# A fused attention and mixture-of-experts kernel: the first two attention steps written ahead of a run-time check, and one subtraction moved behind an eviction

## Chip, cores and metric

One core of one Trainium2 chip. The metric is the device time of one execution in microseconds (us), lower is better. A core has TensorE (PE in the rows; PEld is its weight load), VectorE (DVE), ScalarE (ACT), GpSimd (POOL) and SyncE (SP), which run side by side, each through its own list of instructions, and wait for one another on semaphores. SP issues most of the DMA transfers; POOL issues those whose rows are found by index.

## What is computed

The reference, cut to its core. All values are float32.

```python
# q, k, v: 4 batches x 8 heads x 768 positions x 64;  n_global = 8, n_local = 96
scores = scale * q @ k.T
keep = is_global | is_local                 # key < n_global, or 0 <= rel < n_local
scores = scores - slope[h] * dist           # dist = rel, or n_local for far global keys
a = softmax(where(keep, scores, -1e9))
x = (a @ v) as 3072 rows of 512
# first mixture: rows with x @ w_skip > 0 go to their best of 8 experts
y = gate * (relu(x @ w1[e]) @ w2[e]);  x = x + y      # 512 -> 1024 -> 512
# second: dense
out = (sigmoid(x @ w_gate) * (x @ w_val)) @ w_out      # 512 -> 1536 -> 512
```

## The kernel before, in words

The order of the work is written by hand: each engine has one function that lists its instructions, and waits on counting semaphores tie them together. There is no scheduler.

**Attention.** A step is one block of 128 query rows of two heads; `STEPS` is 24 a batch, 96 in all. Two steps make a pair `m`. As long as `n_global` and `n_local` are small, a query block needs only 256 keys (128 for the first block of a sequence). For one pair, in order: `scores(m)` on TensorE (8 passes, from the loaded tile `raw`), `lowest_of(b, s)` on VectorE for each step (adds the position bias, takes the minimum; signals `low_done`), `exp_of(b, s)` on ScalarE (signals `exp_done`), `prob_transposes` on TensorE (signals `pt_done`), `pt_evac` on ScalarE, `values(m)` on TensorE, then a scaling on VectorE. TensorE runs ahead by one pair: `scores(m + 1)` is written in front of the transposes of pair `m - 1`, and `scores(2)` waits for `low_done` 2, that is for both steps of pair 0. `keep_busy(n)` issues `n` products of an identity matrix that nobody reads.

**The check.** If `n_global` is over 32 or `n_local` is out of range, a slow general path ("wide") has to run first. VectorE works the flag out (`wide_f`, `wide_i`) and signals `wide_known`. Every engine then calls `wide(eng)`:

```python
            eng.wait_ge(wide_known, 1)
            return eng.value_load(wide_i[0:1, 0:1], min_val=0, max_val=1)
```

It reads the flag into a register and branches over the body of the general path, which these inputs do not take. On TensorE, VectorE and ScalarE this check stands in front of the first attention step. The biases of the first two heads come from `first_bias(0)` (key block of the diagonal) and `window_bias(0)` (two key blocks), which signal `bias_done`.

**Experts.** Rows are sorted into slots of 256 rows; `slot` counts them over all experts, and with these inputs there are eight. For each slot TensorE makes hidden = rows x w1, then results = hidden x w2 in two halves of 128 rows: half `t = 0` ends with `g2_half`, then come the transposes of the next slot's rows (`slot_transposes`, `st_done`), then half `t = 1`, which ends with `g2_done`. Values are split into a high and a low part for precision: ScalarE makes the high part of the next slot's rows (`sTh`, signals `sT_hi`), VectorE the low part (`low_of_rows(slot + 1)`: `sTl`). VectorE also adds the gated results to the rows (`rrow`, signals `y_done` for each half), and POOL scatters each half into the tensor `mixed` (`y_scattered`). The last expert has beside this the first two weight groups of the next stage to prepare (`first_weights`, `sums_of`, `low_of_weights`). After its last slot there is no further slot; the transposes, the high part and the low part of "the next rows" are made there all the same, of rows that nobody uses.

**Dense stage.** SP's `load_x(0)` reads the first 1,024 rows of `mixed` back as four tiles `xq`. It waits for the scatter of half `t = 0` of the last slot alone; what half `t = 1` adds is put in by a product with `delta_h`, `delta_l` in `first_fill`. TensorE begins the stage with 8 products that nobody reads (L2122) and then `first_fill`, which waits for `xq`.

## Time and profile before

| | |
|---|---|
| median of 3 runs | 968.38 us (967.86 to 969.16) |
| profiled execution, whole | 968.62 us |
| its span in the trace | 966.9 us |
| TensorE busy | 953.5 us, 99% of the span |
| VectorE, ScalarE, GpSimd busy | 654.4, 512.2, 205.9 us |
| chain of work that ended last | 94% on TensorE |

The rows below are of the profiled execution; times in them count from the start of its span, which leaves 1.7 us of the execution outside. A busy TensorE is not one at its peak: the ends of matmuls are modelled, and matmuls overlap. In a timeline row the first number is the start, the second the length, and the brackets say how long the engine was idle before it and who ended that.

### The profile page before, as it was taken

What the parts mean: (1) busy time and instruction counts of PE and PEld (TensorE: products, weight loads), DVE (VectorE), ACT (ScalarE), POOL (GpSimd) and SP (SyncE); (2) the same over time, 40 slices, a digit from 0 to 9 for tenths busy, and PEclk for the clock granted to TensorE, in tenths of its full rate; (3) what the DMA queues carried; (4) which work ended last, traced back from release to release, by engine and by line L of the source; (5) the groups of instructions that cost most, each with busy time, mean ns of one, the idle gap of its engine ahead of it and who ended that gap; (6) DMA issues with size and microseconds to landing.
All of it is one profiled execution on the core that took longest, in us unless ns stands there. A gap on an engine that the chain in (4) does not pass through costs nothing.

```text
span 966.9 us, 16872 instructions
## 1 busy us (share of the span) xinstructions
PE 953.5 (99%) x5648; PEld 799.6 (83%) x5649; DVE 654.4 (68%) x1522; ACT 512.2 (53%) x1086; POOL 205.9 (21%) x229
## 2 busy tenths in 40 slices
PE   8999999999999999899999999999999999999998
PEld 6777778798899999788888888888888888888887
DVE  6887877765666266497777766677777847766653
ACT  5888888444444144364445554444455634445443
POOL 2405142731211111203223000223220012232100
PEclk9999999999999999999999999999999999999999
DMA  7677675689877265342211243512122432120242
GB/s 262 251 295 270 253 266 190 249 293 331 285 249 249 65 239 196 119 140 91 66 45 55 78 137 124 174 44 66 44 66 89 132 128 66 44 66 12 83 138 95
DMA packets 59660, 146.14 MB, mean 151 GB/s; under 512 B 6336, under 2 KB 12480, under 8 KB 59584
## 3 DMA queue, kind: packets, MB, share of 16 engines
q1 hardware_dynamic: 52624, 120.92, 37.2%
q0 software_dynamic: 6960, 24.27, 7.2%
q8 instruction: 40, 0.66, 0.3%
q14 instruction: 36, 0.29, 0.1%
HBM read 116.77 MB, written 28.40 MB: 150 GB/s over the span
## 4 chain that ended last, share of the span: by engine, by line
PE 94%; DMA 2%; DVE 2%; ACT 1%; issue 1%; POOL 0%; ACTq 0%; DVEq 0%; POOLq 0%; SPq 0%
PE bank L2026 34%; PE bank L1772 13%; PE bank L1773 13%; PE bank L1774 13%; PE bank L1788 5%; PE bank L1798 5%; PE bank L1814 5%; PE bank L1828 2%; DMA wraw<-in_w_dram 1%; PE bank L1954 1%; PE bank L2016 1%; PE bank L1766 1%; PE bank L1939 1%; DVE w1l L1295 1%; ACT w1h L1602 0%
## 5 line engine op out<-in xcount | busy, mean ns | idle before, releaser
L2026 PE MATMUL bank<-xh,ws_h 128*128 128x512 f32 x490 | 190.6, 389 | 0.0
L2026 PE MATMUL bank<-xl,ws_h 128*128 128x512 f32 x490 | 190.6, 389 | 0.0
L2026 PE MATMUL bank<-xh,ws_l 128*128 128x512 f32 x490 | 190.6, 389 | 0.0
L845 POOL TENSOR_TENSOR p<-p,p 128x512 f32<-128x512 f32 x35 | 46.3, 1324 | 387.5 <-DVE p L1405 387.5
L1772 PE MATMUL bank<-woh,hh 128*128 128x512 f32 x288 | 112.8, 392 | 0.0
L1774 PE MATMUL bank<-woh,hl 128*128 128x512 f32 x288 | 112.1, 389 | 0.0
L1773 PE MATMUL bank<-wol,hh 128*128 128x512 f32 x288 | 112.1, 389 | 0.0
L2026 PEld LDWEIGHTS bank<-xh,ws_h 128*128 128x128 f32 x490 | 92.0, 188 | 19.1
L2026 PEld LDWEIGHTS bank<-xl,ws_h 128*128 128x128 f32 x490 | 92.0, 188 | 19.1
L2026 PEld LDWEIGHTS bank<-xh,ws_l 128*128 128x128 f32 x490 | 92.0, 188 | 19.1
L1512 ACT ACTIVATE prob<-score,lowest 128x256 f32<-128x256 f32 (+1 forms) x192 | 91.3, 481 | 7.4 <-DVE lowest L998 7.4
L1772 PE MATMUL bank<-sTh,w1h 128*128 128x256 f32 x288 | 80.7, 280 | 0.4 <-DVE sTl L1224 0.4
L1773 PE MATMUL bank<-sTl,w1h 128*128 128x256 f32 x288 | 80.5, 279 | 0.0
L1774 PE MATMUL bank<-sTh,w1l 128*128 128x256 f32 x288 | 80.4, 279 | 0.0
L1379 DVE TENSOR_TENSOR hl<-hid,hh 128x512 fp32r<-128x512 f32 x72 | 49.6, 689 | 44.6 <-ACT hh L1672 44.6
L1672 ACT ACTIVATE hh<-hid 128x512 fp32r<-128x512 f32 x72 | 45.2, 628 | 52.3 <-PE bank L1774 49.9
L1562 ACT ACTIVATE hTh<-bank 128x512 fp32r<-128x512 f32 x36 | 21.4, 595 | 92.2 <-PE bank L1774 91.7
L998 DVE CUSTOM_DVE_ANT_0 score<-bank,bias_win 128x256 f32<-128x256 f32 x160 | 60.0, 421 | 7.4 <-issue 5.7
L1522 ACT ACTIVATE probT<-bank 128x512 f32<-128x512 f32 (+1 forms) x96 | 51.0, 560 | 25.2 <-PE bank L1798 24.4
L1774 PEld LDWEIGHTS bank<-woh,hl 128*128 128x128 f32 x288 | 54.1, 188 | 11.3
L1772 PEld LDWEIGHTS bank<-woh,hh 128*128 128x128 f32 x288 | 54.1, 188 | 11.3 <-issue 0.4
L1773 PEld LDWEIGHTS bank<-wol,hh 128*128 128x128 f32 x288 | 54.1, 188 | 10.8
(266 smaller groups left out, 2004.9 us busy)
## 6 DMA issues: line engine op xcount, KB each, us to landing
wraw<-in_w_dram SPq DMA_DIRECT2D x64, 512.0 KB, 5.5
graw<-in_w_gated_dram SPq DMA_DIRECT2D x36, 512.0 KB, 3.6
woraw<-in_w_out_dram SPq DMA_DIRECT2D x72, 256.0 KB, 2.6
raw<-in_qk_dram SPq DMA_DIRECT2D x48, 336.0 KB, 6.5
vs<-in_own_prev_dram SPq DMA_DIRECT2D x16, 768.0 KB, 5.0
mixed<-xs SPq DMA_DIRECT2D x12, 512.0 KB, 3.2
xq<-mixed SPq DMA_DIRECT2D x12, 512.0 KB, 6.2
out_dram<-ostage SPq DMA_DIRECT2D x22, 256.0 KB, 2.0
```

The costliest lines, as they stand in the source:

```text
L845: pool.tensor_tensor(p7[:], p7[:], p1[:], ALU.add).then_inc(u3_done, 1)
L998: ins = dve.tensor_tensor_reduce(out=score[s % 2][:, t, lo:hi], in0=sp_bank[s % 4][t][:, lo:hi], in1=bias, scale=-HD ** -0.5, scalar=3e38, ...
L1379: dve.tensor_tensor(hl[u % 3][:], hid[:, c, h * HALF:(h + 1) * HALF], hh[u % 3][:].bitcast(f32), ALU.subtract).then_inc(hl_done, 1)
L1512: ins = act.activation(prob[s % 2][:, t, lo:hi], score[s % 2][:, t, lo:hi], ACT.Exp, bias=lowest[:, s % 2, t:t + 1], scale=-1.0, accum_out ...
L1522: act.activation(probT[n % 2][:, :, lo:2, :], pt_bank[n % 2][:].rearrange("p (t w c) -> p t w c", t=2, w=2)[:, :, lo:2, :], ACT.Copy).then ...
L1772: pe.matmul(dst, a_hi, b_hi, start=start, stop=False)
L1773: pe.matmul(dst, a_hi, b_lo, start=False, stop=False)
L1774: return pe.matmul(dst, a_lo, b_hi, start=False, stop=stop)
L1788: ins = pe.matmul(sp_bank[s % 4][t][:, lo:hi], both[half, i * P:(i + 1) * P], both[half, end - (hi - lo):end], start=True, stop=True)
L1798: ins = pe.transpose(pt_bank[n % 2][:, (2 * t + w) * P:(2 * t + w + 1) * P], prob[n % 2][:, t, w * P:(w + 1) * P], ident[:])
L1814: ins = pe.matmul(o_bank[t * HD:(t + 1) * HD, i * P:(i + 1) * P], vs[pr % 2][:, 1 - w, t, qi, :], probT[i][:, t, w, :], start=(w == 1 or q ...
L2026: ins = pe.matmul(bank, w[:, a + k], x[:, q, k], start=(first and k == 0 and i == 0), stop=(k == 1 and i == 2), skip_group_check=not first)
```

## The change

Two edits that touch different ends of the program.

First, on TensorE, VectorE and ScalarE the work of pair 0 up to the exponentials stands ahead of the check, and `keep_busy(9)` at the start is `keep_busy(4)`. VectorE's setup is ordered anew: the three comparisons for the flag come first, and the cast that makes the flag known stands behind the 384-wide `near`.

Second, in the slots of the last expert (`results_first`) VectorE evicts half `t = 0` before it makes the low part of the next rows.

```diff
+            dve.tensor_scalar(wide_f[:, 0:1], n_glob, float(GLOB), None, ALU.is_gt)
+            dve.tensor_scalar(wide_f[:, 1:2], n_loc, float(PREV + 1), None, ALU.is_gt)
+            dve.tensor_scalar(wide_f[:, 2:3], n_loc, 1.0, None, ALU.is_lt)
             dve.tensor_scalar(dist[:], near[:], n_loc, BIG, ALU.is_ge, ALU.mult)
             link(dve.tensor_scalar(away[:], away[:], n_glob, BIG, ALU.is_ge, ALU.mult))
-
-            dve.tensor_scalar(wide_f[:, 0:1], n_glob, float(GLOB), None, ALU.is_gt)
-            dve.tensor_scalar(wide_f[:, 1:2], n_loc, float(PREV + 1), None, ALU.is_gt)
-            link(dve.tensor_scalar(wide_f[:, 2:3], n_loc, 1.0, None, ALU.is_lt))
-            link(dve.tensor_reduce(wide_f[:, 3:4], wide_f[:, 0:3], AX.X, ALU.max))
+            dve.tensor_reduce(wide_f[:, 3:4], wide_f[:, 0:3], AX.X, ALU.max)
+            link(dve.tensor_tensor(near[:], near[:], dist[:], ALU.max))
             dve.tensor_copy(wide_i[:], wide_f[:, 3:4]).then_inc(wide_known, 1)
-
-            link(dve.tensor_tensor(near[:], near[:], dist[:], ALU.max))
             link(dve.scalar_tensor_tensor(dist[:], away[:], n_loc, near[:], ALU.max, ALU.min))
...
             first_bias(0)
+            dve.wait_ge(bias_done, 1)
+            lowest_of(0, 0)
+            window_bias(0)
+            dve.wait_ge(bias_done, 2)
+            lowest_of(0, 1)
 
             is_wide = wide(dve)
...
-            def slot_work(slot, pieces):
+            def slot_work(slot, pieces, results_first):
...
-                low_of_rows(slot + 1)
+                if not results_first:
+                    low_of_rows(slot + 1)
                 dve.wait_ge(rrow_in, 16 * slot + 16)
                 alone(dve)
                 dve.tensor_copy(dest[:], rrow[:, :, DM + 1])
                 for t in range(2):
+                    if t and results_first:
+                        low_of_rows(slot + 1)
                     if t and pieces == first_weights:
                         low_of_weights(1)
...
+            for i in range(2):
+                exp_of(0, i)
+            is_wide = wide(act)
...
                     for i in range(2):
-                        exp_of(b, 2 * g + i)
+                        if m:
+                            exp_of(b, 2 * g + i)
...
-            keep_busy(9)
+            keep_busy(4)
...
+            scores(0)
+            keep_busy(4)
             is_wide = wide(pe)
             with pe.If(is_wide > 0):
-                pe.wait_ge(bias_done, 1)
+                pe.wait_ge(low_done, 2)
...
-                    if m == 0:
-                        scores(0)
-                        keep_busy(4)
```

How it stands on ScalarE at the start of the program; `TENSOR_LOAD wide_i` is the check, `prob<-score` the exponentials of `exp_of`, `probT<-bank` the `pt_evac`. Before:

```order
L1496 ACTIVATE act_one<-ident 128x1 [waits ident_ready]
L461 TENSOR_LOAD wide_i [waits wide_known]
L461 ISA x2
L1498 COMPARE_AND_BRANCH
...
L1512 ACTIVATE prob_135,sums<-score_133,lowest 128x128 [waits low_done]
L1512 ACTIVATE prob_135,sums<-score_133,lowest 128x128
L1512 ACTIVATE prob_136,sums<-score_134,lowest 128x256 [waits low_done]
L1512 ACTIVATE prob_136,sums<-score_134,lowest 128x256
L1522 ACTIVATE probT_137<-bank 128x2x128 [waits pt_done]
```

and with the change:

```order
L1502 ACTIVATE act_one<-ident 128x1 [waits ident_ready]
L1510 ACTIVATE prob_135,sums<-score_133,lowest 128x128 [waits low_done]
L1510 ACTIVATE prob_135,sums<-score_133,lowest 128x128
L1510 ACTIVATE prob_136,sums<-score_134,lowest 128x256 [waits low_done]
L1510 ACTIVATE prob_136,sums<-score_134,lowest 128x256
L461 TENSOR_LOAD wide_i [waits wide_known]
L461 ISA x2
L1518 COMPARE_AND_BRANCH
...
L1530 ACTIVATE probT_137<-bank 128x2x128 [waits pt_done]
```

The check, which stood ahead of the four exponentials, stands between them and the first `pt_evac`.

On TensorE at the same place (`bank<-ident` is `keep_busy`, `bank<-raw` the scores). Before:

```order
L1766 MATMUL bank<-ident 128x128 x8
L461 TENSOR_LOAD wide_i [waits wide_known]
...
L1788 MATMUL bank<-raw_126 128x128 [waits raw_in0]
L1788 MATMUL bank<-raw_126 128x128
L1788 MATMUL bank<-raw_126 128x256 x2
L1766 MATMUL bank<-ident 128x128 x4
L1788 MATMUL bank<-raw_127 128x256 [waits raw_in1]
```

and with the change:

```order
L1775 MATMUL bank<-ident 128x128 x3
L1797 MATMUL bank<-raw_126 128x128 [waits raw_in0]
L1797 MATMUL bank<-raw_126 128x128
L1797 MATMUL bank<-raw_126 128x256 x2
L1775 MATMUL bank<-ident 128x128 x4
L461 TENSOR_LOAD wide_i [waits wide_known]
...
L1797 MATMUL bank<-raw_127 128x256 [waits raw_in1]
```

`scores(0)` and the four fillers behind it moved ahead of the check, and five fillers in front of them are gone.

On VectorE at the end of the last expert's first slot (`wsum` is `sums_of(1)`, `sTl` the low part of the next rows, `dest` the row numbers for the scatter, `rrow` the evictions, `ws_l` is `low_of_weights(1)`). Before:

```order
L1264 TENSOR_TENSOR wsum<-graw_201,wsum 128x256 [waits sum_chain]
L1223 REGISTER_ALU
L1224 TENSOR_TENSOR sTl<-bank,sTh 128x1024 [waits sT_hi]
L1239 ISA
L1241 CAST dest<-rrow 128x2 [waits rrow_in]
L1245 REGISTER_ALU
L1247 SCALAR_TENSOR_TENSOR rrow<-bank,rrow 128x512 [waits g2_half]
L1270 TENSOR_TENSOR ws_l_168<-graw_201,ws_h_166 128x512 [waits sum_chain,gw_hi]
```

and with the change:

```order
L1269 TENSOR_TENSOR wsum<-graw_201,wsum 128x256 [waits sum_chain]
L1242 ISA
L1244 CAST dest<-rrow 128x2 [waits rrow_in]
L1250 REGISTER_ALU
L1252 SCALAR_TENSOR_TENSOR rrow<-bank,rrow 128x512 [waits g2_half]
L1225 REGISTER_ALU
L1226 TENSOR_TENSOR sTl<-bank,sTh 128x1024 [waits sT_hi]
L1275 TENSOR_TENSOR ws_l_168<-graw_201,ws_h_166 128x512 [waits sum_chain,gw_hi]
```

The subtraction into `sTl` moved from in front of `dest` to behind the first eviction.

## Rows read from the trace of the kernel before

**Rows 1.** Page, chain that ended last: shares of the span by engine.

```profile
PE 94%; DMA 2%; DVE 2%; ACT 1%; issue 1%; POOL 0%; ACTq 0%; DVEq 0%; POOLq 0%; SPq 0%
```

**Rows 2.** Busy time by stretch: PE, PEld, DVE, ACT, POOL, granted clock, DMA share, GB/s.

```profile
60.00:170.00 110.00, 110.00 (x1087) 86.93 (x1084) 85.62 (x441) 92.42 (x317) 37.12 (x53) 1.00 0.72 258
256.00:398.00 142.00, 142.00 (x925) 128.16 (x925) 78.91 (x94) 56.57 (x69) 25.32 (x29) 1.00 0.59 203
```

**Rows 3.** Timeline, VectorE, from the flag to both minima of pair 0.

```profile
6.11 0.15 DVE L883 TENSOR_REDUCE wide_f<-wide_f 128x1 f32<-128x3 f32 x1
6.30 0.15 DVE L884 CAST wide_i<-wide_f 128x1 int32<-128x1 f32 x1
6.37 0.55 DVE L886 TENSOR_TENSOR near<-near,dist 128x384 f32<-128x384 f32 x1
...
7.61 0.66 DVE L890 SCALAR_TENSOR_TENSOR bias<-dist 128x128 f32<-128x128 f32 x2
...
9.32 0.29 DVE L998 CUSTOM_DVE_ANT_0 score<-bank,bias 128x128 f32<-128x128 f32 x1 [1.05 <-PE bank L1788]
...
10.73 0.42 DVE L998 CUSTOM_DVE_ANT_0 score<-bank,bias_win 128x256 f32<-128x256 f32 x1 [0.22 <-DVE bias_win L890]
...
11.43 0.08 DVE L998 DVE_READ_ACCUMULATOR2_ANT lowest<- 128x1 f32 x1
```

**Rows 4.** Timeline, TensorE, ScalarE and GpSimd over the same start.

```profile
3.12 4.21 PE L1766 MATMUL bank<-ident 128*128 128x128 f32 x18 [3.12 <-POOL ident L669]
...
7.54 1.11 POOL L680 COPY turner<-ident 128x128 f32<-128x128 f32 x4 [4.48 <-issue]
...
7.65 0.93 PE L1788 MATMUL bank<-raw 64*128 64x128 f32 x8 [0.32 <-issue]
...
9.60 1.13 PE L1788 MATMUL bank<-raw 64*128 64x256 f32 x8
...
11.75 1.13 PE L1788 MATMUL bank<-raw 64*128 64x256 f32 x8
...
12.45 0.19 ACT L1512 ACTIVATION_READ_ACCUMULATOR prob<-score,lowest 128x1 f32 x1
...
13.29 1.03 ACT L1522 ACTIVATE probT<-bank 128x256 f32<-128x256 f32 x2 [0.65 <-PE bank L1798]
...
14.37 0.42 PEld L1814 LDWEIGHTS bank<-probT,vs 128*64 128x64 f32 x8 [0.36 <-ACT probT L1522]
```

**Rows 5.** DMA issues from 1.5 to 1.9 us: KB, us to landing.

```profile
raw<-in_qk_dram SPq DMA_DIRECT2D x1, 336.0 KB, 3.8
```

**Rows 6.** Timeline, VectorE, at a boundary between two experts.

```profile
247.30 0.69 DVE L1231 SCALAR_TENSOR_TENSOR hTl<-bank,hTh 128x512 fp32r<-128x512 f32 x1 [0.51 <-issue]
```

**Rows 7.** Timeline, VectorE, end of the last expert.

```profile
398.24 0.43 DVE L1264 TENSOR_TENSOR wsum<-graw,wsum 128x256 f32<-128x256 f32 x1
399.26 1.23 DVE L1224 TENSOR_TENSOR sTl<-bank,sTh 128x1024 fp32r<-128x1024 f32 x1 [0.59 <-ACT sTh L1557]
400.40 0.16 DVE L1241 CAST dest<-rrow 128x2 int32<-128x2 f32 x1
400.47 0.75 DVE L1247 SCALAR_TENSOR_TENSOR rrow<-bank,rrow 128x512 f32<-128x512 f32 x1
...
403.86 0.75 DVE L1247 SCALAR_TENSOR_TENSOR rrow<-bank,rrow 128x512 f32<-128x512 f32 x1 [0.57 <-PE bank L1774]
405.46 0.75 DVE L1468 SCALAR_TENSOR_TENSOR wol<-bank,rrow,wol 128x512 fp32r<-128x512 f32 x1 [0.85 <-ACT wol L1738]
```

**Rows 8.** Timelines of GpSimd, SyncE and TensorE, each from its own: scatter, load, unread products, first fill.

```profile
402.04 1.08 POOL L820 DMA_INDIRECT mixed<-rrow,dest  x1 [8.35 <-DVE rrow L1247]
...
404.98 2.03 SPq L607 DMA_DIRECT2D xq<-mixed  x4
...
403.53 2.03 PE L2122 MATMUL bank<-w2h,hTh 128*128 128x512 f32 x8
408.96 0.66 PE L2079 MATMUL bank<-ident,xq 128*128 128x128 f32 x4 [3.40 <-DMA xq<-mixed]
```

More of the change, by code:

```diff
@@ L900, in window_bias, with lowest_of @@
                 ins.then_inc(bias_done, 1)
-            first_bias(0)
+            def lowest_of(b, s):
+                qi, pr = s % NQ, s // NQ
+                lo, hi = windows(qi)
+                n = STEPS * b + s
+                dve.wait_ge(s_done, n // 2 * 2 + 2)
+                if n >= 2:
+                    dve.wait_ge(exp_done, n - 1)
+                alone(dve)
+                for t in range(2):
+                    h = 2 * pr + t
+                    bias = bias_0[:, h, :] if qi == 0 else bias_win[:, h, :]
+                    ins = dve.tensor_tensor_reduce(out=score[s % 2][:, t, lo:hi], in0=sp_bank[s % 4][t][:, lo:hi],
+                                                   in1=bias, scale=-HD ** -0.5, scalar=3e38, op0=ALU.add, op1=ALU.min,
+                                                   accum_out=lowest[:, s % 2, t:t + 1])
+                ins.then_inc(low_done, 1)
+            first_bias(0)
+            dve.wait_ge(bias_done, 1)
[3 more added lines that the diff above has]
+            lowest_of(0, 1)
             is_wide = wide(dve)
@@ L984, in _ @@
                                       wide_logit[:, bass.ds(t, 1), :], ALU.add).then_inc(wide_o_done, 1)
-            def lowest_of(b, s):
-                qi, pr = s % NQ, s // NQ
-                lo, hi = windows(qi)
-                n = STEPS * b + s
-                dve.wait_ge(s_done, n // 2 * 2 + 2)
-                if n >= 2:
-                    dve.wait_ge(exp_done, n - 1)
-                alone(dve)
-                for t in range(2):
-                    h = 2 * pr + t
-                    bias = bias_0[:, h, :] if qi == 0 else bias_win[:, h, :]
-                    ins = dve.tensor_tensor_reduce(out=score[s % 2][:, t, lo:hi], in0=sp_bank[s % 4][t][:, lo:hi],
-                                                   in1=bias, scale=-HD ** -0.5, scalar=3e38, op0=ALU.add, op1=ALU.min,
-                                                   accum_out=lowest[:, s % 2, t:t + 1])
-                ins.then_inc(low_done, 1)
             def take_parts(m):
@@ L1295, in piece @@
                     dve.tensor_tensor(lo, wraw[j % 4][:], hi.bitcast(f32), ALU.subtract).then_inc(w_lo, 1)
-                slot_work(gone, first_weights if isinstance(e, int) and e == NE - 1 else piece)
+                last = isinstance(e, int) and e == NE - 1
+                slot_work(gone, first_weights if last else piece, last)
                 with dve.If(n > 1):
                     with dve.Fori(1, n) as t:
-                        slot_work(gone + t, None)
+                        slot_work(gone + t, None, last)
             dve.wait_ge(first_n_done, 1)
@@ L1496, in _ @@
             act.activation(act_one[:, 0:1], ident[:, 0:1], ACT.Exp)
-            is_wide = wide(act)
-            with act.If(is_wide > 0):
-                with act.Fori(0, HEADS * NQ) as u:
-                    act.wait_ge(wide_low_done, u + 1)
-                    alone(act)
-                    act.activation(w_score[:], w_score[:], ACT.Exp, bias=w_low[:], scale=1.0,
-                                   accum_out=w_sum[:]).then_inc(wide_exp_done, 1)
             def exp_of(b, s):
@@ L1515, in exp_of @@
                 ins.then_inc(exp_done, 1)
+            for i in range(2):
+                exp_of(0, i)
+            is_wide = wide(act)
+            with act.If(is_wide > 0):
+                with act.Fori(0, HEADS * NQ) as u:
+                    act.wait_ge(wide_low_done, u + 1)
+                    alone(act)
+                    act.activation(w_score[:], w_score[:], ACT.Exp, bias=w_low[:], scale=1.0,
+                                   accum_out=w_sum[:]).then_inc(wide_exp_done, 1)
             def pt_evac(n):
```

7 lines of the change are left out of this document (3 added, 4 removed).

## Prediction, written before the changed kernel had run

> **What bounds the kernel now.** I read the chain that ended last first: 94% of it lies on TensorE [rows 1]. The table by stretch then says how firmly: from 60 to 170 us, in the middle of attention, TensorE is busy 110.00 us of 110.00, and from 256 to 398 us, in the experts, 142.00 of 142.00 [rows 2]. No other engine comes near: ScalarE has 92.42 in the first stretch, VectorE 78.91 of 142.00 in the second. So in those stretches nothing can be gained by moving work of other engines, and a time that is won or lost ahead of them is handed on whole: TensorE simply starts its unbroken row of matmuls earlier or later. The transfers there are issued on semaphores of the engines and start earlier with them. What the change can move are the places where TensorE does not yet, or not now, have work. It touches two: the first 15 us, and the hand-over from the experts to the dense stage, where TensorE is idle for 3.40 us because the tile `xq` has not landed [rows 8].
>
> **Part one, the start.** The order now: VectorE finishes `first_bias(0)` at 7.61 + 0.66 = 8.27, then stands 1.05 us in the check and takes the first minimum at 9.32; both minima of pair 0 are signalled at 11.43 + 0.08 = 11.51 [rows 3]. TensorE's `scores(2)` starts 0.24 later, at 11.75, and from 7.65 to there it had work all the time, part of it filler [rows 4]. `pt_evac` follows at 13.29, and the second half of `values(0)` at 14.37, released by ScalarE's `probT`; from there TensorE goes on without a gap worth the name. So 14.37 is the time to follow.
>
> VectorE. The check leaves this path. The new order of the setup saves two of its waits: the small operations at 6.11 and 6.30 stand 0.19 apart for 0.15 of work each, and with a 384-wide operation between them the wait is covered. I take 0.22 for both, so the bias ends at 8.05. In exchange `lowest_of(0, 0)` now waits for the bias directly; the same wait in front of `lowest_of(0, 1)` shows 0.22 [rows 3]. So the first minimum starts at 8.05 + 0.22 = 8.27 instead of 9.32, and everything behind it up to `low_done` 2 comes 1.05 us earlier: 10.46. `wide_known` comes later: behind `near`, whose 0.55 us and a wait are now in front of the cast, about 6.8 instead of 6.45.
>
> TensorE. It can begin `scores(2)` at 10.46 + 0.24 = 10.70 if it has nothing else left. Its first tile is issued at 1.55 and takes 3.8 us [rows 5], so it lands at 5.35, and `scores(0)` starts at about 5.42. Here the speed matters. The 18 filler passes from 3.12 take 4.21 us, 0.23 each; the 16 passes from 9.60 to 11.75 take 2.15, 0.13 each, though half of them are twice as wide [rows 4]. TensorE is on the lower of its two levels (1.2 GHz) until about 7.65 and on the higher (2.4) after. `scores(0)` with its fillers is 9.60 - 7.65 = 1.95 us at the higher level. From 5.42 to 7.65 it gets 2.23 / 2 = 1.12 of that done, the rest takes 0.83, so it ends at 8.5. The check follows. TensorE had the flag at 6.45 and started `scores(0)` at 7.65, GpSimd its first copy at 7.54: 1.2 and 1.09 us for flag, load and branch [rows 3, 4]. TensorE spent that time in queued fillers, idle for 0.32 only, and between 256 and 398 us it passes six changes of expert, each with two such loads, with no idle time at all [rows 2]. So its sequencer runs ahead of the array, and the check (6.8 + 1.2 = 8.0) is over before 8.5. `scores(1)` and its fillers take the 2.15, to 10.65. That is just under 10.70: gain there 1.05.
>
> ScalarE. The exponentials of step 1 end at 12.45 + 0.19 = 12.64 now [rows 4], hence 11.59. Then comes what the change adds to this path: the check, which before lay in ScalarE's idle time. Without it `pt_evac` would start 1.05 earlier, at 12.24, so it has 0.65 us of cover. Its price after a busy engine has two bounds. VectorE's own check started its next instruction 1.05 us after the last one ended [rows 3]. At the boundary between two experts VectorE executes two such loads and a branch and shows only 0.51 between the operations [rows 6]; that would be wholly covered. I take the first, since it is the same load of the same flag on an engine that has just been busy: 11.59 + 1.05 = 12.64, and the gain that reaches `values(0)` is 13.29 - 12.64 = **0.65 us**. The other bound gives 1.05.
>
> The Trainium skill ("TensorE: Matmul & The Clock Gate", on engine queue depths) gives TensorE a queue of 64 instructions and ScalarE one of 8. By that the four exponentials would be queued and the check run beside them, for a gain of 1.05; no row of this trace shows ScalarE in that situation.
>
> VectorE's check, now between the minima of step 1 and step 2, costs nothing: 10.46 + 1.05 puts step 2 at 11.5, as now (it follows 11.43 directly), and its result is used only after `pt_evac`. Tiles of later pairs, issued up to 5 us before they are needed, don't bind.
>
> **Part two, the last expert.** The order now on VectorE: `sums_of(1)` ends with the operation at 398.24; the low part of the next rows waits for ScalarE until 399.26 and takes 1.23; then `dest` at 400.40 and the first eviction at 400.47 [rows 7]. The product it evicts was complete before `sums_of(1)` ended at 398.67: ScalarE's `sTh`, ready at about 399.2, takes it about 1 us, comes after the transposes, and these come after the product. With the change `dest` follows `sums_of(1)` at the spacing of such operations, 0.34 after 398.24, at 398.58, and the eviction 0.07 later, at 398.65: 400.47 - 398.65 = **1.82 us** earlier. From there follow the hand-over [rows 8]: the scatter at 402.04, SP's load at 404.98, the first fill at 408.96. Each of them waits for the one before and for nothing else: GpSimd was idle for 8.35 us, SP's queue is empty, TensorE idle for 3.40. All three move by 1.82, and the first fill starts at 407.14. What caps it: the 8 unread products end at 403.53 + 2.03 = 405.56, and the correction `delta_l` of half 1 is ready at 405.46 + 0.75 = 406.21 [rows 7], which does not move; both are under 407.14, so nothing of the 1.82 is lost. The displaced subtraction and the low parts of the weights behind it have from 399.4 until the second eviction at 403.86, where VectorE waits 0.57 us now; the work in between is the same, so that does not move. Its result is used by nobody after the last slot.
>
> **Sum.** 0.65 + 1.82 = 2.47 us. The profiled execution took 968.62, so 966.15; it is 0.24 above the median of the runs, so against them **965.9 us**, 0.26% below 968.38. I take 0.2% (1.9 us) as what a measurement of this kernel can tell from no change: its three runs span 1.3 us.
>
> **Rivals.**
>
> A. *The forecast*, 965.9: 38%.
>
> B. *ScalarE's check is covered* (the bound of 0.51, and the queue depths of the Trainium skill): 1.05 + 1.82 = 2.87, 965.5. 26%.
>
> C. *TensorE's start gives it back.* The fillers are fewer and there is a gap of about 0.4 us before the first tile lands, so the higher level may come later than 7.65. If it comes at t, `scores(2)` starts at 5.42 + 1.95 + 2.15 + (t - 5.42) / 2 = 6.81 + t / 2, and the gain of part one is 11.75 - 6.81 - t / 2 = 4.94 - t / 2: 0.3 for t = 9.3, minus 0.65 for t = 11.2. The same loss comes about if the check does wait for the fillers to drain: 8.5 + 1.2 + 2.15 = 11.85, minus 0.1. In all 1.2 to 2.1 us are gained: 966.3 to 967.2. For it: the level did take until 7.65 with fillers in an unbroken row. Against it: the gap is small. 20%. The Trainium skill ("TensorE: Matmul & The Clock Gate", Part 1) says that the moment of the rise differs from run to run by some 0.5 us; that alone moves a single time by 0.25.
>
> D. *The earlier scatter is hidden anyway*: TensorE's next fills wait for something that has not moved. Only part one counts, 967.3 to 967.7. For it: the four tiles need 2.03 us of issuing and share the DMA engines with weights. Against it: those weights are issued behind them in the same queue and move too. 9%.
>
> E. *Slower.* The same mechanism as C carried further, from where it decides: the total is 1.82 + 4.94 - t / 2 = 6.76 - t / 2, zero for a rise at t = 13.5 and a loss of 1.9 from t = 17.4. With t at 20, 971.6. Only attention's own matmuls would then bring the level up. The rows show it up by 7.65 after 4.5 us of work, so 7%, with what I have overlooked in it.
>
> **How the numbers follow.** A and B lie beyond 0.2% faster, 64%. C lies partly beyond it, but mostly within, and D within: 29%, with what is left of E 30%. Slower 6%. The range leaves out E, the far end of D, and what noise puts under B: 965.0 to 967.6, since C holds down to 967.2 and D begins at 967.3.
>
> **What would show it.** In the changed profile: the first minimum at 8.3 and not 9.3; `scores(0)` at 5.4 and half as fast as at 7.65; `scores(2)` at 10.7; ScalarE's first `pt_evac` at 12.6 with about 1.05 us of idle time in front that no engine released (B: 12.2); the second half of `values(0)` at 13.7. At the end: the eviction 1.8 us closer to the operation `wsum`, no subtraction between them; TensorE idle for 1.6 us before the first fill instead of 3.4; and the same lengths from scatter to load and from load to fill. I am wrong if matmuls stay 0.23 apart beyond 8 us, if a gap opens in TensorE between `scores(0)` and `scores(1)`, or if the fills behind the first wait for a transfer.

## The result, and the profile after

The changed kernel takes 965.93 us (median of 7 runs, 963.95 to 966.45). The kernel before, in the same comparison, takes 968.38 us (967.43 to 970.19, also 7). The ratio is 0.9969 with a 95% interval of 0.9957 to 0.9981. The profiled execution took 966.12 us, its span is 964.5 us. The forecast was 965.9. As a number it was right. Its sum, 0.65 + 1.82, was not: one term was right, the other had the wrong sign, and two things that it left out made up for that.

The page of the changed kernel, the chain that ended last by engine, against [rows 1]:

```profile
PE 96%; DVE 1%; DMA 1%; ACT 1%; issue 0%; SPq 0%; DVEq 0%; POOLq 0%; ACTq 0%
```

Busy time by stretch in the changed kernel, against [rows 2] (columns as there):

```profile
60.00:170.00 110.00, 110.00 (x1089) 87.07 (x1087) 85.43 (x440) 92.75 (x318) 36.69 (x52) 1.00 0.72 258
256.00:398.00 142.00, 142.00 (x925) 128.12 (x924) 79.31 (x96) 56.32 (x69) 25.25 (x28) 1.00 0.59 201
```

TensorE still has no idle time in the middle of attention and in the experts. So, as before, only the two ends of the change can tell.

The start on TensorE in the changed kernel, against [rows 4]:

```profile
3.12 2.08 PE L1775 MATMUL bank<-ident 128*128 128x128 f32 x8 [3.12 <-POOL ident L669]
5.41 1.65 PE L1797 MATMUL bank<-raw 64*128 64x128 f32 x8 [0.22 <-DMA raw<-in_qk_dram]
6.99 2.07 PE L1775 MATMUL bank<-ident 128*128 128x128 f32 x8
9.00 2.08 PE L1797 MATMUL bank<-raw 64*128 64x256 f32 x8
11.01 1.39 PE L1775 MATMUL bank<-ident 128*128 128x128 f32 x8
12.32 1.14 PE L1797 MATMUL bank<-raw 64*128 64x256 f32 x8
```

The same eight passes of `keep_busy(4)` take 2.07 us at 6.99, and the eight of a `scores` 2.08 at 9.00, against 1.14 at 12.32. TensorE is at the lower level (1.2 GHz) until about 11.5 us, four microseconds longer than before. I take the moment from the spacing. The filler group that starts at 11.01 is followed 1.31 us later by `scores(2)`; at the lower level that distance is 2.01 (6.99 to 9.00), at the higher 1.08 (7.64 to 8.72 in the last experiment below). So t + (1 - t / 2.01) x 1.08 = 1.31, t = 0.50, and the rise is at 11.51.

VectorE and ScalarE at the same place in the changed kernel, against [rows 3] and [rows 4]:

```profile
8.05 0.29 DVE L911 CUSTOM_DVE_ANT_0 score<-bank,bias 128x128 f32<-128x128 f32 x1 [0.23 <-DVE bias L888]
...
10.25 0.08 DVE L911 DVE_READ_ACCUMULATOR2_ANT lowest<- 128x1 f32 x1
11.44 0.42 DVE L911 CUSTOM_DVE_ANT_0 score<-bank,bias_win 128x256 f32<-128x256 f32 x1 [1.11 <-PE bank L1797]
...
13.86 1.03 ACT L1530 ACTIVATE probT<-bank 128x256 f32<-128x256 f32 x2 [2.40 <-PE bank L1807]
```

VectorE is early, as meant: the first minimum starts at 8.05 instead of 9.32, and both are there at 10.33 instead of 11.51. Nobody uses it. `scores(2)` starts 2 us after that, and ScalarE waits 2.40 us, for TensorE. The second half of `values(0)` starts at 14.95 instead of 14.37 (not the forecast 13.7): the first edit costs 0.58 us.

The end of the last expert on VectorE in the changed kernel, against [rows 7]:

```profile
397.61 0.43 DVE L1269 TENSOR_TENSOR wsum<-graw,wsum 128x256 f32<-128x256 f32 x1
397.96 0.16 DVE L1244 CAST dest<-rrow 128x2 int32<-128x2 f32 x1
398.07 0.75 DVE L1252 SCALAR_TENSOR_TENSOR rrow<-bank,rrow 128x512 f32<-128x512 f32 x1
398.74 1.22 DVE L1226 TENSOR_TENSOR sTl<-bank,sTh 128x1024 fp32r<-128x1024 f32 x1
...
403.23 0.75 DVE L1252 SCALAR_TENSOR_TENSOR rrow<-bank,rrow 128x512 f32<-128x512 f32 x1 [0.74 <-PE bank L1783]
```

and the hand-over from there, on GpSimd, SyncE and TensorE, each from its own timeline, against [rows 8]:

```profile
399.64 1.08 POOL L820 DMA_INDIRECT mixed<-rrow,dest  x1 [5.79 <-DVE rrow L1252]
...
402.59 2.03 SPq L607 DMA_DIRECT2D xq<-mixed  x4
...
402.90 2.03 PE L2130 MATMUL bank<-w2h,hTh 128*128 128x512 f32 x8
406.40 0.66 PE L2087 MATMUL bank<-ident,xq 128*128 128x128 f32 x4 [1.47 <-DMA xq<-mixed]
```

The eviction follows the last sum by 0.46 us instead of 2.23, which is 1.77 gained (forecast 1.82). From it the scatter is 1.57 away in both kernels, the load another 2.95 (2.94 before), the first fill another 3.81 (3.98). TensorE's idle time there fell from 3.40 to 1.47. The second eviction keeps its distance: it stands 5.62 us behind the last sum in both.

The two profiles don't add up by the edits alone. The first fill is 2.56 us earlier, of which the end edit and the shorter landing give 1.94. The other 0.62 is there ahead of the edit, although the start was 0.58 late: 1.2 us were won in between, where the work is the same. They lie behind attention. TensorE waits there for `at_spot`, a tile with which VectorE prepares the placing of rows in the slots; before and changed:

```profile
185.70 0.36 PE L1939 MATMUL bank<-at_spot,lasth 128*128 128x256 f32 x1 [0.51 <-DVE at_spot L1078]
186.28 0.36 PE L1947 MATMUL bank<-at_spot,lasth 128*128 128x256 f32 x1 [0.51 <-DVE at_spot L1081]
```

Up to this wait the late start is still there in full: it stands 171.33 us behind the second half of `values(0)` in both, and in all fourteen profiled executions of this document 171.31 to 171.34. From there to the last sum it is 212.54 us before and 211.33 in the changed kernel. How much of that is scatter is taken up at the end of the experiments.

### The profile page after: what moved, and what is told of

The parts are those of the page before. It is cut to its first block, busy times and chain, and to the rows that moved or that the text cites. A ratio compares the mean times of both kernels' runs of the same rounds, so it can differ in the third digit from the quotient of the medians.

```text
span 964.5 us, 16852 instructions
## 1 busy us (share of the span) xinstructions
PE 953.8 (99%) x5638; PEld 799.4 (83%) x5639; DVE 653.8 (68%) x1522; ACT 511.8 (53%) x1086; POOL 206.0 (21%) x229
## 4 chain that ended last, share of the span: by engine, by line
PE 96%; DVE 1%; DMA 1%; ACT 1%; issue 0%; SPq 0%; DVEq 0%; POOLq 0%; ACTq 0%
PE bank L2034 35%; PE bank L1781 14%; PE bank L1783 14%; PE bank L1782 14%; PE bank L1797 5%; PE bank L1807 5%; PE bank L1823 5%; PE bank L1837 2%; PE bank L2024 1%; PE bank L1962 1%; PE bank L1947 1%; DMA raw<-in_qk_dram 0%; DMA xq<-mixed 0%; PE bank L2087 0%; ACT prob L1510 0%
## 5 line engine op out<-in xcount | busy, mean ns | idle before, releaser
L1781 PEld LDWEIGHTS bank<-woh,hh 128*128 128x128 f32 x288 | 54.1, 188 | 11.3 <-issue 0.5
```

What stands on the lines that cost most here:

```text
L1781: pe.matmul(dst, a_hi, b_hi, start=start, stop=False)
```

## Experiments

Each was timed beside the kernel before, in four comparisons: e1 to e4, e5 to e8, e9 to e11, and e12. The kernel before has medians of 968.96, 969.11, 969.07 and 968.52 in them, so a difference of a few tenths between kernels of different comparisons says nothing. Here are all, with landmarks of their profiled executions: the second half of `values(0)`, the first eviction of the last expert, TensorE's idle time ahead of the first fill, and in how many executions the mean granted clock of the whole kernel was 1.000 / 0.999 / lower.

| kernel | median us (lowest to highest, n) | values(0), 2nd half | eviction | idle | clock |
|---|---|---|---|---|---|
| before, these four comparisons | 969.02 (966.80 to 972.12, 72) | 14.37 | 400.47 | 3.40 | 20 / 3 / 49 |
| changed, first comparison | 965.93 (963.95 to 966.45, 7) | 14.95 | 398.07 | 1.47 | 7 / 0 / 0 |
| e1: end edit alone | 966.08 (965.60 to 967.47, 6) | 14.46 | 397.99 | 1.23 | 6 / 0 / 0 |
| e2: start edit alone | 970.21 (967.17 to 971.23, 12) | 14.85 | 399.77 | 3.22 | 2 / 0 / 10 |
| e3: changed, 5 fillers first | 965.22 (965.03 to 966.01, 5) | 13.97 | 397.49 | 2.00 | 4 / 1 / 0 |
| e4: changed, no later fillers | 967.18 (964.90 to 968.56, 12) | 13.71 | 396.84 | 1.33 | 8 / 2 / 2 |
| e5: before, 16 unread products | 967.86 (966.71 to 969.04, 12) | 14.30 | 400.40 | 0.92 | 11 / 1 / 0 |
| e6: changed, again | 965.98 (964.18 to 967.45, 9) | 14.81 | 397.93 | 1.06 | 8 / 1 / 0 |
| e7: 9 fillers first, no later ones | 965.74 (964.56 to 966.70, 7) | 14.06 | 397.91 | 1.12 | 7 / 0 / 0 |
| e8: e7, ScalarE's check first | 965.41 (964.98 to 965.90, 6) | 14.05 | 397.18 | 1.44 | 6 / 0 / 0 |
| e9: changed, no unread products | 967.47 (966.32 to 968.59, 12) | 14.66 | 397.79 | 3.60 | 0 / 0 / 12 |
| e10: changed, 7 fillers first | 965.30 (964.56 to 966.42, 7) | 14.09 | 397.21 | 1.50 | 5 / 2 / 0 |
| e11: e10 with two checks | 965.61 (964.06 to 967.29, 6) | 14.06 | 397.97 | 1.39 | 5 / 1 / 0 |
| e12: e10, none behind scores(1) | 965.19 (964.41 to 965.52, 5) | 13.10 | 396.14 | 1.16 | 5 / 0 / 0 |

### The two edits apart (e1, e2)

e1 is the kernel before with the second edit alone. Its lines in `slot_work`:

```diff
-                low_of_rows(slot + 1)
+                if not results_first:
+                    low_of_rows(slot + 1)
...
+                    if t and results_first:
+                        low_of_rows(slot + 1)
```

> The kernel before with the second edit alone (last expert's first half evicted ahead of the low part of the next rows). Theory L (the late level: the first edit loses about 0.6 us because TensorE stays on its lower level until about 11 us; all that is gained comes from the end and from chance in the transfers between 200 and 256 us): gain 1.8 to 1.9 us against before, at least as much as both edits together. Theory F (the forecast: 0.65 from the start and 1.82 from the end): gain 1.8 too, but 0.65 short of both edits together. Both expect the eviction within 0.5 us of the last operation of wsum, and TensorE idle for about 1.5 us before its first fill.

e2 is the changed kernel with this switched off for the last expert:

```diff
-                slot_work(gone, first_weights if last else piece, last)
+                slot_work(gone, first_weights if last else piece, False)
...
-                        slot_work(gone + t, None, last)
+                        slot_work(gone + t, None, False)
```

> The changed kernel with the second edit undone, so the first edit alone. Theory L: 0 to 0.6 us slower than before; in its profile scores(0) at 5.4, matmuls 0.23 us or more apart until about 11 us, scores(2) at 12.3, the second half of values(0) at 14.9 or later. Theory F: 0.65 us faster than before; scores(2) at 10.7, that second half at 13.7.

e1 has a ratio of 0.9969 (0.9957 to 0.9981), the same as the whole change. e2 has 1.0011 (1.0000 to 1.0021). So the second edit alone has the whole gain, and the first alone does not help. e1 gains 2.9 us on the medians of its comparison (968.96 before), though the wait that it removes is 1.8. e2 loses 1.25, though `values(0)` is only 0.5 late. In the profile of e2 the hand-over shows something that the profiled execution of before had not; its TensorE rows:

```profile
408.10 1.12 PE L2087 MATMUL bank<-ident,xq 128*128 128x128 f32 x4 [3.22 <-DMA xq<-mixed]
408.86 0.78 PE L2092 MATMUL bank<-woh,wol 128*128 128x512 f32 x1
```

and its busy time from 405 to 410 us, with the granted clock behind the five engines:

```profile
405.00:410.00 5.00, 1.90 (x7) 1.61 (x8) 0.53 (x1) 0.00 (x0) 0.00 (x0) 0.73 0.90 288
```

The first fill takes 1.12 us and not 0.66, and the granted clock is 0.73: after 3.22 us without work TensorE starts the dense stage at the lower level. The table of clocks says that this is common. Of 72 executions of the kernel before, 49 have a mean clock of 0.998 or less; in the changed kernel none of 16. Within the kernel before, the time follows it: median 967.85 at 1.000 (20 executions), 969.18 at 0.998 (39), 970.86 at 0.996 (9); three are at 0.999 and one at 0.995, the slowest, with 972.12.

### Is it the idle gap? (e5, e9, e6)

A third theory, G: the gap at the hand-over lowers the clock, and the second edit gains by shortening it. It is tested from both sides. e5 leaves the kernel before as it is and only fills part of the gap with products that nobody reads:

```diff
-            for _ in range(8):
+            for _ in range(16):
                 pe.matmul(banks[0][:], hTh[:, 0, 0:P], w2h[1][:, 0, :], start=True, stop=True)
```

> The kernel before with 16 instead of 8 unread products at the hand-over; everything else as it was. Theory G (TensorE's idle gap of 3.4 us at the hand-over lowers its clock in part of the executions, and the second edit's gain is in part the removal of that): idle time ahead of the first fill about 1.5 us, mean granted clock 1.0 in nearly all runs, median 0.7 to 1.0 us below the kernel before (967.7 to 968.2 where that has 968.9), and no run above 969.3. Rival H (only the moved wait counts, and the clock falls elsewhere): time and clocks as those of the kernel before.

e9 puts the gap back into the changed kernel, without delaying anything, by `range(0)` at the same place.

> The changed kernel without the 8 unread products at the hand-over. The first fill stays where it is, at about 406; TensorE's idle time ahead of it grows from 1.5 to about 3.4 us, as long as in the kernel before. Theory G (an idle gap of that length lowers TensorE's clock in most executions): mean granted clock 0.998 or less in most runs, median 967.1 to 967.5 us, 1.2 to 1.5 above the changed kernel. Rival H (what stands ahead of the gap doesn't matter for the clock): clock 1.0 and 965.9 to 966.1 us.

> The changed kernel once more, unchanged, as the one to compare the next two with: 965.9 us, mean granted clock 1.0 in nearly all runs.

Both sides answer. e5: mean clock 1.000 in 11 of 12 executions, median 967.86; the kernel before had 969.11 in that comparison. It gains 1.25 us without moving the first eviction. e9: mean clock 0.998 or less in 12 of 12, median 967.47, 1.5 above the changed kernel (965.98, e6; the kernel before is at 969.07 and 969.11 in the two comparisons). TensorE in the profile of e9:

```profile
406.39 1.12 PE L2087 MATMUL bank<-ident,xq 128*128 128x128 f32 x4 [3.60 <-DMA xq<-mixed]
407.16 0.78 PE L2092 MATMUL bank<-woh,wol 128*128 128x512 f32 x1
```

The first fill starts at the same time as in the changed kernel (406.40), and is 1.12 long instead of 0.66. The products behind the six fills start 7.02 us after the first fill in e9 and 5.47 in the changed kernel; the lower level costs 1.55 there. In e2 it is 8.28, so 2.81. Those are the two steps of the medians above, 1.3 and 3.0. The expected loss of the kernel before follows: (39 x 1.3 + 9 x 3.0) / 72 = 1.1 us, the gain of e5 (1.16 against all 72). e2 can be taken apart in the same way: four of its twelve executions are at 0.998 and six at 0.996, (4 x 1.3 + 6 x 3.0) / 12 = 1.9 us, 0.8 more than before, and with the 0.5 of its start that makes the 1.25. Why the deeper fall is so frequent in e2, with a gap of 3.22 us that is shorter than before, no run shows; the length of the gap alone does not order it. The Trainium skill ("TensorE: Matmul & The Clock Gate", on oscillation) describes the same thing for a kernel whose every tile waits for a transfer; here it happens once in a program: in 49 of 72 executions of the kernel before, whose profile shows 3.40 us of idle time, and in none of 16 of the changed kernel, with 1.47 and 1.06.

One prediction of mine for e5 was sharper than the result: no run above 969.3, met; median 0.7 to 1.0 below, 1.25 found.

### What the first edit costs, and why (e3, e4, e7, e10, e12)

Theory L: TensorE's clock rises late, since its work at the start is thinner. Rival F: the forecast's reasons hold. e3 adds a fifth filler in front (`keep_busy(5)`), which covers the 0.22 us that TensorE waited for its first tile; e4 drops both groups of fillers behind `scores(0)` and `scores(1)`.

> The changed kernel with five fillers instead of four ahead of scores(0), which closes the idle time of TensorE before its first tile lands (4 fillers end at about 5.0 us, the tile lands at 5.35, a fifth ends at 5.46). Theory L with the gap as its cause: the higher level comes at 7 to 8 us again, scores(2) at 10.7, and the kernel is 0.6 to 1.2 us faster than the changed one. If the gap is not the cause (the level rises at a moment that differs from run to run): the same as the changed kernel within 0.3 us, and the rise may fall anywhere between 7 and 12 us.

> The changed kernel without the fillers behind scores(0) and behind scores(1) (8 of the 12; nobody reads their results). Theory L: at the lower level these fillers stand on the path, 2.0 and 1.3 us of it; without them scores(2) waits for low_done alone and starts at 10.5 to 10.8, and the kernel is 0.5 to 1.5 us faster than the changed one, unless the level then comes still later: each us later costs 0.5. Theory F: the fillers lie beside VectorE's work and removing them changes nothing, within 0.2 us.

Both expectations were missed in part: the rise in e3 was to be at 7 to 8 us again, and e4 was to be faster than the changed kernel. TensorE in e3:

```profile
5.55 1.65 PE L1797 MATMUL bank<-raw 64*128 64x128 f32 x8
7.13 2.07 PE L1775 MATMUL bank<-ident 128*128 128x128 f32 x8
9.13 1.20 PE L1797 MATMUL bank<-raw 64*128 64x256 f32 x8
```

One filler more and no gap, and `scores(1)` takes 1.20 instead of 2.08: the rise is at 9.3 instead of 11.5, and the second half of `values(0)` at 13.97, 0.98 earlier than in the changed kernel. TensorE in e4:

```profile
5.50 1.65 PE L1797 MATMUL bank<-raw 64*128 64x128 f32 x8 [0.31 <-DMA raw<-in_qk_dram]
7.93 2.08 PE L1797 MATMUL bank<-raw 64*128 64x256 f32 x8 [0.78 <-issue]
10.45 1.77 PE L1797 MATMUL bank<-raw 64*128 64x256 f32 x8 [0.44 <-DVE lowest L911]
```

Here TensorE works less and is still at the lower level at 10.45, but since it has less to do it is at `values(0)` at 13.71, earlier than all the others so far. Fillers at the lower level are not free: in the changed kernel the two groups stand in front of `scores(2)` for 2.01 and 1.31 us, and the rise comes at 11.5 with them and at 11.8 without (1.70 from `scores(2)` to the transposes at 12.15, where the lower level takes 2.01 and the higher 1.06). (Its time did not follow: 967.18 is 1.2 us above the changed kernel instead of 0.5 to 1.5 below. Two of 12 executions have a clock of 0.998, and its profile shows 0.9 us of waiting for VectorE's `wol` after 410. I didn't settle whether the start has a part in that.) The gap of 0.78 in front of `scores(1)`, released by nothing that the profile names, is TensorE's check when no fillers cover it: it ends 1.20 us behind the flag, which is cast from 6.58 to 6.73 in e4; the forecast had 1.2.

e7 has `keep_busy(9)` in front, as before, and none behind; e8 is told below.

```diff
-            keep_busy(4)
+            keep_busy(9)
...
             scores(0)
-            keep_busy(4)
             is_wide = wide(pe)
...
-                    if m == 0:
-                        keep_busy(4)
```

> The changed kernel with nine filler groups in one piece ahead of the first scores(0) and none between scores(0), scores(1) and scores(2). Theory L (in the changed kernel TensorE's clock rises only at about 11.1 us because the products are spread out behind waits, and that delay is what part one lost): the higher level by 7.7 us as in the kernel before, scores(0) at about 7.4, scores(2) at 10.5 to 10.9, second half of values(0) at 13.5 to 13.7 instead of 14.95, and the whole 0.8 to 1.4 us under the changed kernel. Rival F (the start is bound by the smallest-value chain of VectorE and not by TensorE's level): second half of values(0) at 14.5 or later, within 0.4 us of the changed kernel.

e10 is the changed kernel with `keep_busy(7)` in front, and e12 is e10 without the fillers behind `scores(1)`.

> The changed kernel with keep_busy(7) instead of keep_busy(4) at the start: the fillers end after the first tile has landed, so that TensorE works without a gap from 3.1 us through scores(0), and scores(0) starts at about 6.3. Theory L (unbroken work keeps the rise of the clock at 7.7 us, as in the kernel before): scores(0) done by 8, first minimum at 8.05 to 8.4, low_done 2 at about 10.5, scores(2) at 10.6 to 10.9, pt_evac at 12.1 to 12.3 and the second half of values(0) at 13.2 to 13.4; so the 1.05 us that the check cost on VectorE are gained whole, if ScalarE's check is covered. If ScalarE's check costs 1.05 us behind its exponentials as forecast: pt_evac at 12.6, the second half of values(0) at 13.7. Rival (the rise depends on where scores(0) stands and not on the gap): passes still 0.23 apart beyond 9 us, second half of values(0) at 14.3 or later.

> keep_busy(7) at the start as in the run with seven, and without the fillers behind scores(1), which there kept TensorE until 11.47 us although low_done 2 had come at 10.50. If the row of TensorE's own products is all that holds scores(2): it starts at 10.75, pt_evac at 12.2 to 12.35, the second half of values(0) at 13.3 to 13.4, the 1.05 us of VectorE's check gained whole, and the time 0.7 us below the run with seven (964.6). ScalarE's check has then only 0.6 us between the last exponential and pt_evac: if it costs the forecast 1.05 there, pt_evac is at 12.7 and the second half of values(0) at 13.7; if it costs no more than the 0.56 to 0.65 that the runs before leave it, it stays hidden. Rival (the shorter row lowers the clock again): passes of scores(2) at the lower level, second half of values(0) at 14.1 or later.

TensorE in e10:

```profile
3.12 3.36 PE L1775 MATMUL bank<-ident 128*128 128x128 f32 x14 [3.12 <-POOL ident L669]
6.40 1.65 PE L1797 MATMUL bank<-raw 64*128 64x128 f32 x8
7.99 1.40 PE L1775 MATMUL bank<-ident 128*128 128x128 f32 x8
9.31 1.13 PE L1797 MATMUL bank<-raw 64*128 64x256 f32 x8
10.38 1.16 PE L1775 MATMUL bank<-ident 128*128 128x128 f32 x8
11.47 1.14 PE L1797 MATMUL bank<-raw 64*128 64x256 f32 x8
```

and in e12:

```profile
3.12 3.35 PE L1775 MATMUL bank<-ident 128*128 128x128 f32 x14 [3.12 <-POOL ident L669]
6.40 1.31 PE L1797 MATMUL bank<-raw 64*128 64x128 f32 x8
7.64 1.16 PE L1775 MATMUL bank<-ident 128*128 128x128 f32 x8
8.72 1.13 PE L1797 MATMUL bank<-raw 64*128 64x256 f32 x8
10.48 1.14 PE L1797 MATMUL bank<-raw 64*128 64x256 f32 x8 [0.62 <-DVE lowest L911]
```

The rise came at 8.5 in e10 (1.32 from filler to `scores(1)`, by the working above) and at 7.2 in e12, whose program is the same up to there (1.24 from `scores(0)` to the fillers; 1.59 at the lower level, as in e10, and 0.86 at the higher, 7.58 to 8.44 in e5). The expected 7.7 was met by neither. In e7, TensorE's scores follow the 18 filler passes of the kernel before without a break:

```profile
7.26 2.79 PE L1797 MATMUL bank<-raw 64*128 64x128 f32 x16
```

Sixteen such passes take 1.99 at the higher level, so the rise is only at about 9.0 (8.5 in e8, where they take 2.54), and e7 missed its expectation of 7.7 too. And in e9, whose start is that of the changed kernel, the first tile came late:

```profile
5.86 1.65 PE L1797 MATMUL bank<-raw 64*128 64x128 f32 x8 [0.66 <-DMA raw<-in_qk_dram]
9.44 1.57 PE L1797 MATMUL bank<-raw 64*128 64x256 f32 x8
10.94 1.16 PE L1775 MATMUL bank<-ident 128*128 128x128 f32 x8
```

Its break is three times as long as in the changed kernel, and the rise, at 10.4 by the same working, is a microsecond earlier. Put together, the fourteen traces say this. Where eight filler passes and then a break stand in front of `scores(0)`, the rise is at 10.4 (e9, break 0.66), 11.1 (e6, 0.33), 11.3 (e2, 0.20), 11.5 (changed, 0.22) and 11.8 (e4, 0.31, with two more breaks behind it). Where ten or more passes stand there, it is at 9.3 or before in all nine: at 7.2 to 9.3 in the six without a break, and no later than 7.74 in before, e1 and e5, although 0.32 to 0.46 us are idle behind their 18 passes. So the thin start does go with the late rise, as theory L has it, but the length of the break does not order the moments, and fewer passes and the break at the tile always come together in these kernels: which of the two counts is not shown. Within one program the moment varies by more than a microsecond between executions (11.5 and 10.4; 8.5 and 7.2). The Trainium skill ("TensorE: Matmul & The Clock Gate", Part 1) allows some 0.5 us to either side; the executions of e10 and e12 are 1.3 apart.

In e7 `scores(2)` waits 1.38 us for VectorE, whose first minimum waited for the late `scores(0)`; in e10 it waits for TensorE's own fillers. In e12 neither holds it: it starts at 10.48, and the second half of `values(0)` at 13.10, 1.27 earlier than in the kernel before. That is what moving VectorE's check was worth from the start, 1.05 and the better order of the setup.

The time didn't follow in full: e12 has 965.19, 0.8 below the changed kernel and not at the 964.6 expected, for a start 1.85 earlier; and the kernel before is 0.6 lower in its comparison than in that of e6. The ratios to the kernel before, 0.9960 (0.9947 to 0.9974) and 0.9966 (0.9955 to 0.9978), overlap, as do those of e3, e7, e8, e10 and e11 with the changed kernel's. So what is said of the start rests on the landmarks of the profiled executions; the timed runs don't tell these kernels from the changed one. In its profile the 1.85 is still there at the first fill (404.16, 2.24 earlier). Then part of it is lost; the two fills of e12 that wait:

```profile
404.16 0.66 PE L2085 MATMUL bank<-ident,xq 128*128 128x128 f32 x4 [1.16 <-DMA xq<-mixed]
...
409.16 0.66 PE L2085 MATMUL bank<-ident,xq 128*128 128x128 f32 x4 [1.17 <-DMA xq<-mixed]
```

A later tile of `xq` came 5 us after the first and cost TensorE another 1.17. Such a second wait is in the profiles of e1 (1.42), e4 (0.23), e11 (1.09) and e12 (1.17). In e5 and e6 the fifth fill starts 0.49 us behind the product before it, instead of 0.23, so they lose about 0.26 there, and e7 0.1; before, the changed kernel, e3, e8 and e10 lose nothing. Which condition decides it stays open.

### The price of ScalarE's check (e8, e11)

e8 is e7 with `is_wide = wide(act)` in front of the two `exp_of` again, in ScalarE's idle time. e11 is e10 with that line written twice.

> The kernel of the run before with ScalarE's check put back ahead of its first exponentials, that is, in a stretch in which ScalarE waits. It prices ScalarE's check where the first edit puts it. If the check costs about 1.05 us behind a busy ScalarE (as forecast) the eviction that it delays moves from about 12.65 to 12.4 us and the whole is 0.2 to 0.3 us faster than with the check behind; if the check is covered there too, nothing changes; if it costs more than 1.3 us, the gain is above 0.5 us.

> The kernel of the run before with ScalarE's check written twice, one behind the other (the first one's register is not used, both read the same flag). It makes the price of the check visible where one is hidden behind the wait for the transposes. If the load is a matter of ScalarE's sequencer alone and runs ahead beside the exponentials: nothing moves, second half of values(0) as in the run before. If each load starts only when the exponentials are done: pt_evac 0.4 to 1.1 us later than in the run before, released by nothing that the profile names, and the time later by the same.

ScalarE in e7, with the check between the two rows:

```profile
12.23 0.19 ACT L1510 ACTIVATION_READ_ACCUMULATOR prob<-score,lowest 128x1 f32 x1
12.98 1.03 ACT L1530 ACTIVATE probT<-bank 128x256 f32<-128x256 f32 x2 [0.56 <-PE bank L1807]
```

in e8, with no check between them:

```profile
12.22 0.19 ACT L1510 ACTIVATION_READ_ACCUMULATOR prob<-score,lowest 128x1 f32 x1
12.97 1.03 ACT L1530 ACTIVATE probT<-bank 128x256 f32<-128x256 f32 x2 [0.56 <-PE bank L1807]
```

and in e11, with two:

```profile
11.50 0.19 ACT L1510 ACTIVATION_READ_ACCUMULATOR prob<-score,lowest 128x1 f32 x1
12.98 1.03 ACT L1531 ACTIVATE probT<-bank 128x256 f32<-128x256 f32 x2 [1.29 <-PE bank L1808]
```

With and without the check ScalarE starts at the same moment, released by the transposes. One check fits into 0.56 us and two into 1.29. Had it cost the forecast 1.05, `pt_evac` would stand at 13.47 in e7. e12 shows the same 0.56 once more. What the check costs by itself stays open, since in none of the runs it is the last to end; that it is under the 1.05 taken is shown.

### Between attention and the last sum

The other remainder is the stretch from the wait for `at_spot` at about 186 us to the start of the last sum. It is 212.54 us in before and in e5 and 211.74 in e1, which have the old start. With the new start it is 211.27 to 211.37 in eight executions (the changed kernel, e2, e4, e6, e8, e9, e10, e12), 211.72 in e3, 212.06 in e7 and 212.15 in e11. Part of the extra time can be seen as waits of TensorE, for VectorE's `hTl` and `sTl`: 0.7 us in before, 0.9 in e5, 0.5 in e7. The program is the same up to the last expert in before, e5 and e1, so 0.8 us of it is scatter. But all three executions with the old start are slower there than eight of the eleven with the new one, and no run was made that would tell chance from an effect of the first edit: this stays open.

## Why the prediction was right as a number, and where it was wrong

**What bounds the kernel, and that a time won or lost ahead is handed on**: right. The stretches without idle time are unchanged. In all fourteen profiled executions the wait for `at_spot` behind attention stands 171.31 to 171.34 us behind `values(0)`, so what the start wins or loses is handed on whole up to there. The lead of e12 at `values(0)` over the changed kernel, 1.85, is 1.93 at the last expert's eviction, almost 400 us later. Between 186 us and there it holds only within 1.3 us: before and e5 have the same program up to the last expert's eviction and reach it at 400.47 and 400.40; e1 differs from them only behind, and was 0.65 ahead there already.

**Part one, VectorE's path**: right, and a little better than forecast: first minimum at 8.05 (8.27), both at 10.33 (10.46). **TensorE**: the step that failed is "TensorE is on the lower of its two levels (1.2 GHz) until about 7.65 and on the higher (2.4) after", which was carried over from the kernel before into one in which TensorE does other work up to 7.65. The rise was at 11.5; `scores(2)` started at 12.32 and not at 10.70, and the gain of 0.65 became a cost of 0.58. This is rival C, held at 20% and with its formula: 4.94 - 11.5 / 2 = -0.81 against -0.58 measured. What spoke against it, that the gap is small, was no argument: with 0.22 us of gap and one filler less the rise was 2.2 us later than in e3. That the gap is what delays it, as C has it, is not shown either. (In E the loss of 1.9 begins at t = 17.3, not 17.4; nothing hangs on it.) **ScalarE's check**: also wrong, in the other direction. 1.05 was VectorE's row; here it is at most 0.56 and never on the path. Rival B had that term right. The two errors met in one place, so neither could be seen without e7 and e12.

**Part two**: right. 1.77 against 1.82, and each link behind it at its forecast length; idle 1.47 against 1.6. e5 to e1 shows it without the clock: both keep the higher level, and 967.86 - 966.08 is 1.78 us, or 1.63 when each is taken against the kernel before of its own comparison.

**Left out altogether**: that the idle time which the edit shortens also lowers the clock in two executions of three. It is worth 1.16 us in the median (e5). The gap of 3.40 was in view, but the profiled execution was one of those without the fall: its first fill takes 0.66 [rows 8], the higher level. The range of three times doesn't show it either.

**The sum as it should have been**, on the 72 and 16 executions of the two kernels: -0.58 for the start, +1.77 for the wait, +1.16 for the clock is 2.35; 969.02 - 965.96 = 3.06 was found. The 0.7 between them has the size of what two profiled executions of one program differ by ahead of the last eviction (0.8), and I leave it open; that e1, with a start 0.5 earlier than the changed kernel, is no faster belongs to the same remainder. For the two profiled executions the account closes: -0.58 for the start, +1.21 between 186 us and the last sum, +1.77 for the wait and +0.17 for the shorter landing are 2.57, and the first fill is 2.56 earlier. The 1.21 in it is the part without a shown cause; without it the profiled execution would stand at 967.3 and not at 966.1. Against the median of 968.38, where 2.47 was forecast, the result is 2.45: a compensation, not a confirmation.

## What to carry to other kernels

When work is taken out of TensorE's start, or a gap put into it, work out anew when its clock rises; don't carry the moment over from the old trace. Put enough fillers that they reach without a break from the first product to the first data (ten passes did here, eight did not), and leave them out where TensorE has something of its own behind them. Where TensorE waits some 3 us for a hand-over, look at the mean granted clock of every execution and not of the profiled one alone: here eight more products that nobody reads were worth 1.2 us. A wait that is shortened on the way to such a hand-over is then worth more than its length.

## What the runs showed of the hardware that was not expected

- The lower level after an idle gap is not the same in each execution: with 3.40 us of idle time in the profiled one, 20 of 72 have a mean clock of 1.000, 39 lose about 1.3 us, 9 about 3.0; at 3.22 (e2) 10 of 12 lost some, six of them the larger amount; at 3.60 (e9) all 12; at 0.9 to 2.0, in the other kernels, 2 of 82 have a clock of 0.998, both of e4.
- The rise at the start was at 7.2 and 8.5 us with 14 filler passes and then the scores, unbroken; at 8.5 and 9.0 with 18, unbroken, and no later than 7.74 with 18 and 0.32 to 0.46 us idle behind them; at 9.3 with ten, unbroken; at 10.4 to 11.8 with eight and a gap of 0.20 to 0.66.
- The granted clock of the profile reads 1.00 from 0 to 60 us in all these traces, those with passes 0.25 us apart until 11 us too. The start's lower level is seen in the length of the rows alone.
- A load of the flag and the branch behind a busy ScalarE takes at most 0.56 us of its time, where VectorE at the same flag shows 1.05 to 1.11 between two operations.
